# Output copied right behind its place's rounding, and the bias summed from a folded weight, in an attention and two-layer kernel

### What does this kernel compute?

```python
def _attn_ref(q, k, v, agents):
    scale = 1.0 / np.sqrt(q.shape[-1])
    def sm(a, b):
        s = scale * (a @ b.transpose(0, 2, 1))
        s = s - s.max(-1, keepdims=True)
        e = np.exp(s)
        return e / (e.sum(-1, keepdims=True) + 1e-09)
    agent_v = sm(agents, k) @ v
    return sm(q, agents) @ agent_v

def _moe_ref(x, w_in, w_out):
    h = x @ w_in
    g = np.where(h >= 1, h, np.where(h <= -1, 0.0, (h + 1) ** 2 / 4))
    return g @ w_out

def _moe2_ref(x, w_in, w_out, s, b):
    h = x @ w_in
    r = np.maximum(h, 0.0)
    return (s * (r * r) + b) @ w_out
```

### What does the change do?

ScalarE's copy of the output moves from the end of its place to right behind the rounding of the first layer's item there. POOL folds the staged second output weight by four additions (2048 columns to 1024, 512, 256, 128) in the start, and one product instead of 16 forms the bias, now in the first chunk; VectorE copies it at that chunk's end. The scores of the third chunk are made two places earlier in the first chunk, the first items' banks are dealt out in another order, the last of these items uses the bank o, and a few small steps are moved (the rounding and the split of y in the second chunk by a place, one score product ahead of one of the output, one split ahead of a sum).

```diff
--- before.py
+++ after.py
@@ -103,7 +103,7 @@
         o_ps = bank("o")
         job_ps = bank("job")
         y_banks = [y_ps, job_ps]
-        first_banks = [h1_ps[0], h2_ps[0], h1_ps[1], h2_ps[1], h1_ps[2]]
+        first_banks = [h2_ps[1], h1_ps[1], h1_ps[2], h2_ps[0], h1_ps[0]]
 
 
         ident = sb("ident", [128, 128])
@@ -304,15 +305,19 @@
 
             return W_LAST if isinstance(n, int) and n >= (CHUNKS - 1) * TILES else W
 
+        def first_bank(n):
+
+            return o_ps if n == FIRST_ITEMS - 1 else first_banks[n % FIRST_BANKS]
+
         def h1_bank(n, place):
 
             if sharing(n):
-                return first_banks[n % FIRST_BANKS][:, 0:W]
+                return first_bank(n)[:, 0:W]
             return h1_ps[place % H1_BANKS][:, 0:width(n)]
 
         def last_first(bank):
 
-            return max(m for m in range(FIRST_ITEMS) if first_banks[m % FIRST_BANKS] is bank)
+            return max(m for m in range(FIRST_ITEMS) if first_bank(m) is bank)
 
         def h1_before(n):
 
@@ -322,9 +327,12 @@
                 return n - H1_BANKS + 1
             return last_first(h1_ps[n % H1_BANKS]) + 1
 
+        def scores_at(i):
+            return J_SCORES - 2 if first(i) else J_SCORES
+
         def scores_now(i, j):
 
-            return j == J_SCORES and i + 2 < CHUNKS
+            return j == scores_at(i) and i + 2 < CHUNKS
 
         def turns_now(i, j):
 
@@ -332,7 +340,7 @@
 
         def step_of_scores(i, j):
 
-            return j - J_SCORES if i + 2 < CHUNKS else -1
+            return j - scores_at(i) if i + 2 < CHUNKS else -1
 
         def y_bank(c):
             return y_banks[c % 2]
@@ -347,9 +355,6 @@
 
         def after_mlp1(i):
             return isinstance(i, int) and i >= CHUNKS
-
-        def one_mlp(i):
-            return isinstance(i, int) and (i == 1 or i >= CHUNKS)
 
         def at_least(eng, semaphore, count):
             if not isinstance(count, int) or count > 0:
@@ -406,9 +411,11 @@
 
 
         m_parts = [slice(0, 128), slice(128, 512)] + [slice(at, at + 512) for at in range(512, D_FF, 512)]
-        m_banks = [h2_ps[0], h2_ps[1], o_ps, job_ps, o_ps]
+        m_banks = [h2_ps[1], h2_ps[0], o_ps, job_ps, o_ps]
         M_STEPS = [1, 4, 8]
         KEPT = 2
+        FOLDS = 4
+        assert TILES == 1 << FOLDS
         assert len(m_banks) == len(m_parts)
 
         def m_out(n):
@@ -603,18 +610,13 @@
             for n in range(KEPT):
                 make_m(n)
 
-            def sum_w_out2(j):
-
-                if j == 0:
-                    pe.wait_ge(w_out2_loaded, 16)
-                    pe.wait_ge(scales_loaded, 16)
-                    pe.wait_ge(m_split, len(m_parts))
-                share = TILES // MLP2_DELAY
-                for f in range(j * share, (j + 1) * share):
-                    mm = pe.matmul(o_ps[:, 0:WIDE], w_stage[0][:, f * 128:(f + 1) * 128], s_b_cols[:, 1:2].to_broadcast([128, WIDE]),
-                                   start=(f == 0), stop=(f == TILES - 1))
-                if j == MLP2_DELAY - 1:
-                    mm.then_inc(bias_summed, 1)
+            def sum_w_out2():
+
+                pe.wait_ge(w_out2_folded, FOLDS)
+                pe.wait_ge(scales_loaded, 16)
+                pe.wait_ge(m_split, len(m_parts))
+                pe.matmul(o_ps[:, 0:WIDE], w_stage[0][:, 0:128], s_b_cols[:, 1:2].to_broadcast([128, WIDE]),
+                          start=True, stop=True).then_inc(bias_summed, 1)
 
             def y_bank_free(c):
 
@@ -749,7 +751,7 @@
                         pe.wait_ge(g2_used, n)
                     if n == 0:
                         pe.wait_ge(w2_split, 2)
-                        pe.wait_ge(bias_ready, 1)
+                        pe.wait_ge(g1_split, last_first(o_ps) + 1)
                     pe.wait_ge(g2_split, n + 1)
                 if half == 1 and part == 0:
                     pe.wait_ge(o_half_done, n + 1)
@@ -838,8 +840,8 @@
                     score_half(i, phase, 1, 1)
                     h2_half(*at, 0, 2)
                     score_half(i, phase, 1, 2)
+                    score_half(i, phase, 1, 3)
                     o_half(*at, 0, 0)
-                    score_half(i, phase, 1, 3)
                 else:
                     h1_half(*at, 0, 0)
                     o_half(*before, 1, 1)
@@ -881,6 +883,8 @@
                             pe.wait_ge(m_split, 1 + [part.start <= j * 128 < part.stop for part in m_parts].index(True))
 
                         at_least(pe, g1_split, h1_before(n))
+                        if n == FIRST_ITEMS - 1:
+                            pe.wait_ge(bias_ready, 1)
                         h = h1_bank(n, place)
                         pe.matmul(h, m_hi[:, j * 128:(j + 1) * 128], probs_t[:, phase, 0:width(n)], start=True, stop=False)
                         pe.matmul(h, m_lo[:, j * 128:(j + 1) * 128], probs_t[:, phase, 0:width(n)], start=False, stop=True).then_inc(h1_ready, 1)
@@ -913,8 +917,8 @@
                     if turns_now(i, j):
                         pe.wait_ge(y_ready, i)
                         turn_probs(i + 1, job_bank(i))
-                    if isinstance(i, int) and i == 1 and j < MLP2_DELAY:
-                        sum_w_out2(j)
+                    if first(i) and j == scores_at(i):
+                        sum_w_out2()
 
 
                     for lag in second_lags(i, j):
@@ -1031,6 +1035,14 @@
                     for lag in split_lags(i, j):
                         round_g1(i, phase, j, lag)
 
+                    if j == MLP2_DELAY + LAG2 - 1 and chunk(i, phase, -2)[2]:
+                        slot = (phase - 2) % IO_RING
+                        act.wait_ge(g2_used, (i - 1) * TILES)
+
+                        act.wait_ge(out_slot_free[slot], (turns + (phase - 2) // IO_RING) * 16 + 16)
+                        columns = width((i - 2) * TILES)
+                        nc.scalar.activation(out_ring[:, slot, 0:columns], o_ps[:, 0:columns], ACT.Identity, bias=bias_col[:], scale=s_b_cols[:, 0:1]).then_inc(out_ready, 1)
+
                     n2, place2, there2 = item(i, phase, j, TILES + MLP2_DELAY)
                     if there2:
                         act.wait_ge(h2_ready, n2 + 1)
@@ -1045,21 +1057,14 @@
                         at_least(act, g2_split, n2 - WORK_RING + 1)
                         nc.scalar.activation(square2[:, place2 % WORK_RING, 0:width(n2)], relu2[:, place2 % WORK_RING, 0:width(n2)], ACT.Square).then_inc(square2_ready, 1)
 
-                    if step_of_scores(i, j) == 1:
+                    if step_of_scores(i, j) == 1 + first(i):
                         exp_q(i + 2)
                     if turns_now(i, j):
                         keep_probs(i + 1, (phase + 1) % CHUNKS_PER_TRIP, job_bank(i))
-                    if j == (y_step(i) if one_mlp(i) else y_step(i) + 1) and chunk(i, phase, -1)[2]:
+                    if j == (y_step(i) if after_mlp1(i) else y_step(i) + 1) and chunk(i, phase, -1)[2]:
                         columns = width(i * TILES - TILES)
                         act.wait_ge(y_ready, i)
                         nc.scalar.copy(y_hi[:, (phase - 1) % CHUNKS_PER_TRIP, 0:columns], y_sb[:, 0:columns]).then_inc(y_hi_ready, 1)
-                    if j == MLP2_DELAY + LAG2 - 1 and chunk(i, phase, -2)[2]:
-                        slot = (phase - 2) % IO_RING
-                        act.wait_ge(g2_used, (i - 1) * TILES)
-
-                        act.wait_ge(out_slot_free[slot], (turns + (phase - 2) // IO_RING) * 16 + 16)
-                        columns = width((i - 2) * TILES)
-                        nc.scalar.activation(out_ring[:, slot, 0:columns], o_ps[:, 0:columns], ACT.Identity, bias=bias_col[:], scale=s_b_cols[:, 0:1]).then_inc(out_ready, 1)
 
             all_iterations(iteration)
 
@@ -1230,6 +1235,8 @@
             def iteration(turns, phase):
                 i = turns * CHUNKS_PER_TRIP + phase
                 for j in range(TILES):
+                    if i * TILES + j == FIRST_ITEMS:
+                        split_g1(i, phase, j, 2)
                     n, place, there = item(i, phase, j, 1)
                     if there:
                         h = h1_bank(n, place)
@@ -1243,12 +1250,11 @@
                             dve.wait_ge(below_ready, FIRST_ITEMS)
                         make_below(n0, place0)
 
-                    for lag in split_lags(i, j):
-                        split_g1(i, phase, j, lag)
+                    split_g1(i, phase, j, split_lags(i, j)[-1])
                     if first(i) and j in M_STEPS:
                         split_m(KEPT + M_STEPS.index(j))
 
-                    if isinstance(i, int) and i == 1 and j == MLP2_DELAY:
+                    if first(i) and j == TILES - 1:
                         dve.wait_ge(bias_summed, 1)
                         nc.vector.tensor_copy(bias_col[:], o_ps[:, 0:1]).then_inc(bias_ready, 1)
 
@@ -1258,7 +1264,7 @@
                             dve.wait_ge(y_split, i - 1)
```

(21 more changed lines are left out.)

### What did one profiled run look like?

The page is one execution under the profiler, slowest core; times in us unless marked ns, Lnnn a source line. Parts: engine busy times, 40 slices in busy tenths (PEclk is TensorE's granted clock), DMA queues, the critical chain, the costliest instruction groups (busy, mean ns, idle before and its releaser), DMA issues.

```text
span 1098.7 us, 25652 instructions
## 1 busy us (share of the span) xinstructions
PE 1050.9 (96%) x9368; PEld 949.2 (86%) x9368; DVE 900.8 (82%) x1461; ACT 905.9 (82%) x1748; POOL 837.3 (76%) x1222
## 2 busy tenths in 40 slices
PE   8899999999999999999999999999999999999998
PEld 8667988888999998888988888988998998888786
DVE  4786888888888888888888888888888888887866
ACT  3376888888888888888888888888888888888877
POOL 1775887887887887887887887887887888887840
PEclk9898999999999999999999999999999999999999
DMA  9700000000000000000000000000000000000000
GB/s 346 308 14 17 5 24 28 6 23 27 8 21 27 9 20 28 8 21 27 9 20 27 9 20 28 9 20 27 9 20 27 9 20 27 9 11 18 1 11 19
DMA packets 14875, 36.14 MB, mean 33 GB/s; under 512 B 1936, under 2 KB 10912, under 8 KB 14368
## 3 DMA queue, kind: packets, MB, share of 16 engines
q1 hardware_dynamic: 14752, 34.50, 9.1%
HBM read 23.40 MB, written 6.39 MB: 27 GB/s over the span
## 4 chain that ended last, share of the span: by engine, by line
PE 48%; ACT 24%; DVE 15%; issue 8%; DMA 2%; SPq 1%; POOL 1%; ACTq 0%; DVEq 0%; POOLq 0%
PE ps_o L759 11%; PE ps_h L714 11%; ACT sb_g_hi L1016 9%; DVE ps_h L1237 9%; PE ps_h L690 7%; PE ps_job L734 7%; PE ps_y L734 7%; ACT sb_square L1008 6%; ACT sb_square L1046 4%; DVE sb_g_lo L1222 2%; DVE sb_y_lo L1265 2%; ACT sb_out_ring L1062 2%; DVE sb_y L1260 1%; DMA sb_w_stage<-in_moe_w_out 1%; ACT sb_y_hi L1055 1%
## 5 line engine op out<-in xcount | busy, mean ns | idle before, releaser
L1368 POOL TENSOR_TENSOR sb_g_lo<-sb_square,sb_g_hi 128x500 fp32r<-128x500 f32 x376 | 479.6, 1275 | 31.3
L1237 DVE SCALAR_TENSOR_TENSOR ps_h<-sb_square,ps_h 128x500 f32<-128x500 f32 (+1 forms) x400 | 272.0, 680 | 88.4 <-ACT sb_square L1008 83.5
L1016 ACT ACTIVATE sb_g_hi<-ps_h 128x500 fp32r<-128x500 f32 (+1 forms) x400 | 236.3, 591 | 103.8 <-DVE ps_h L1237 103.7
L759 PE MATMUL ps_o<-sb_g_hi,sb_w_out_hi 64*128 64x500 f32 x746 | 290.5, 389 | 30.7 <-ACT sb_out_ring L1062 30.7
L1222 DVE SCALAR_TENSOR_TENSOR sb_g_lo<-ps_h,sb_g_hi 128x500 fp32r<-128x500 f32 (+1 forms) x400 | 270.8, 677 | 35.6 <-ACT sb_g_hi L1016 14.9
L714 PE MATMUL ps_h<-sb_y_hi,sb_w_in_hi 64*128 64x500 f32 x752 | 293.1, 390 | 0.4 <-DVE sb_g_lo L1222 0.3
L714 PE MATMUL ps_h<-sb_y_hi,sb_w_in_lo 64*128 64x500 f32 x752 | 290.2, 386 | 0.0
L714 PE MATMUL ps_h<-sb_y_lo,sb_w_in_hi 64*128 64x500 f32 x752 | 289.9, 386 | 0.0
L759 PE MATMUL ps_o<-sb_g_hi,sb_w_out_lo 64*128 64x500 f32 x746 | 287.5, 385 | 0.0
L759 PE MATMUL ps_o<-sb_g_lo,sb_w_out_hi 64*128 64x500 f32 x746 | 287.3, 385 | 0.0
L1227 DVE TENSOR_SCALAR sb_below<-ps_h 128x500 f32<-128x500 f32 (+1 forms) x376 | 252.6, 672 | 38.7 <-PE ps_h L690 38.7
(11 more groups left out here) (163 smaller groups left out, 2647.1 us busy)
## 6 DMA issues: line engine op xcount, KB each, us to landing
sb_q_ring<-in_q SPq DMA_DIRECT2D x25, 250.0 KB, 2.9
sb_kv_ring<-in_v SPq DMA_DIRECT2D x12, 512.0 KB, 14.3
out<-sb_out_ring SPq DMA_DIRECT2D x24, 250.0 KB, 2.1
sb_kv_ring<-in_k SPq DMA_DIRECT2D x11, 512.0 KB, 10.6
sb_probs_swap<-sb_probs_t SPq DMA_DIRECT2D x48, 95.7 KB
sb_w_stage<-in_moe_w_out SPq DMA_DIRECT2D x2, 1024.0 KB, 12.2
sb_w_stage<-in_moe_w_in SPq DMA_DIRECT2D x1, 1024.0 KB, 17.0
sb_w_in<-in_moe_w_in SPq DMA_DIRECT2D x1, 768.0 KB, 14.7
```

The lines of the kernel that those rows point to most:

```text
L759: mm = pe.matmul(o_ps[:, 0:columns], weights, moving, start=(f == 0 and half == 0 and part == 0), stop=(f == TILES - 1 and half == 1 and p ...
L1016: nc.scalar.activation(g1_hi[:, place % SPLIT_RING, 0:width(n)], h1_bank(n, place), ACT.Relu).then_inc(g1_hi_ready, 1)
L1237: nc.vector.scalar_tensor_tensor(h, square1[:, place % WORK_RING, 0:width(n)], 1.0, h, ALU.min, ALU.add).then_inc(g1_summed, 1)
L1368: nc.gpsimd.tensor_tensor(g2_lo[:, place % SPLIT_RING, 0:columns], square, as_f32(hi), ALU.subtract).then_inc(g2_split, 1)
```

### How fast was the old version?

| | before |
|---|---|
| median of 3 timed runs | 1102.67 us (1098.84 to 1104.17) |
| profiled execution, its own time | 1100.79 us |
| span of the profiled execution | 1098.7 us |
| TensorE busy | 1050.9 us, 96% |
| ScalarE busy | 905.9 us, 82% |
| VectorE busy | 900.8 us, 82% |
| POOL busy | 837.3 us, 76% |
| TensorE busy from 512 to 553 us (one chunk) | 39.63 of 41.00 us |
| chain that ended last | PE 48%, ACT 24%, DVE 15%, issue 8% |

### Faster or slower?

Change in run time: -3.1%.

The changed kernel takes 1068.46 us (median of 4 runs, 1067.39 to 1068.76) against 1102.37 us for the kernel before beside it: ratio 0.9694, 95% interval 0.9669 to 0.972, 33.9 us less. The profiled execution took 1068.6 us, with a span of 1066.5 us; the one before took 1100.79 us, so the two traces differ by 32.2 us and show that much of the 33.9 us between the medians.

What follows compares the result with a forecast made beforehand. The prediction took the loop of ScalarE and VectorE, about 39.8 us per chunk next to TensorE's 39.6, as the bound. About 22 us from the chunks and about 2 us from the start gave 1079 us, range 1070 to 1093.

Steps and rivals of the forecast that it cites:

- The main cause: Middle chunks: with the output copy right behind the rounding, TensorE's 1.27 us wait for the output bank goes.
- the saving per chunk: Middle of the run: 0.9 to 1.1 us of each 40.9 us back, 23 times, about 22 us.
- ScalarE's loop with VectorE: Each chunk after the move: 16 x 2.33 us plus about 2.6 us of extra work, about 39.8 us.
- The tail: Last chunk and after: no term of its own, counted within the 23 equal savings of 0.9 to 1.1 us.
- The start: Start of the run: bias saving against the hold-up by POOL's first fold, together about 2 us gained.
- the bias products: Start: eight places lose their bias share, 0.58 us of TensorE each, half counted, 2 to 3 us gained.
- the fold: Start: POOL's first fold of 1024 columns holds the second chunk's weights up by some 0.6 us.
- The way to a slower end: ScalarE reaches the copy before the bank is complete, delaying relu and squares: 0.4 us more per chunk, about 1112 us.

### Why the prediction missed on the low side

**The main cause, and it was forecast.** The kernel took 1068.46 us where 1079 was forecast, in a range from 1070. ScalarE's copy of the finished output stood behind the relu and two squares of its place, although the output bank had been complete for some 1.7 us, and TensorE, which has one bank for the output, stood still for 1.27 us in a chunk of the middle. With the copy right behind the rounding that wait fell from 30.7 us to 1.6 us over the run, and a chunk from 40.88 to 39.63 us. This one move, made alone, took the kernel from 1100.42 to 1069.74 us; with only this move taken back the changed kernel needed 1099.89 us. The whole change measured 1102.37 to 1068.46 us.

**The step that failed: the saving per chunk was sized too low.** The prediction expected 0.9 to 1.1 us per chunk back, because ScalarE's loop with VectorE would need about 39.8 us beside TensorE's 39.6. TensorE is indeed not what sets the chunk now: leaving out one of the second layer's three partial products (32 of 364 TensorE records per chunk) kept the chunk at 39.65 us. What is left is that loop, in which a place's rounding waits for VectorE's sum and the sum for ScalarE's square; no run changed it by itself. But it needs 39.63 us, not 39.8: sixteen places of 2.32 to 2.33 us make 37.2, and the place with the copy adds 0.65, the places with the next scores and with y about 1.7, the one with the turned weights 0.1. The 39.8 left 1.1 us of 40.9, and the prediction took that as the most, not as the middle. The estimate had carried over the other extras as they stood before, and two of them, the place behind the exponential (2.42 to 2.33 us) and the one with VectorE's copy of y (2.60 to 2.51), shrank by about 0.1 us each once the wait was gone. So the saving was 1.25 to 1.27 us per chunk, 28.0 us over the 22 chunks of the middle, where 22 were forecast for 23.

**The tail was left out.** In the last chunk of the first layer the wait cost more than in the middle: ScalarE's relu waited 2.37 us for TensorE behind the copy, against 1.27 us in a chunk of the middle, and the places after it were slower as well. That chunk fell from 37.74 to 34.72 us, and what follows by 0.45 us: 3.5 us together where the prediction, which counted all chunks alike, had about 1. With 28.0 from the middle that is 31.5 us of the 32.2 that the two traces differ by; the other 1.7 of the 33.9 us is the median of the kernel before lying above its profiled execution, and belongs to no step.

**The start came out near zero, and not by the forecast sum.** The prediction counted 2 us gained, 2 to 3 from the bias products less 0.6 for holding up the second chunk's weights. The two traces show 0.7 us, and the changed kernel with the copy put back measured a ratio of 0.9994 (0.9982 to 1.0006). The term that was sized too low is the fold: while it ran, from 47.68 to 50.02 us, VectorE's product of two SBUF tensors took 1.92 us instead of 0.21 and ended at 50.08. TensorE stood idle 1.90 us behind it, and its granted clock fell to 0.50, the 1.2 GHz level, for the windows from 53 to 60 us. From the start of that product to y's first rounding it is 39.9 us in the changed kernel, 39.8 in the one with the copy put back, 37.8 in the one without a partial product, where the clock was back at 0.96 from 56 to 60 us, 36.8 with the first fold moved later, and 34.4 in both traces of the old start. So the fold's place cost 1.0 to 3.1 us in these traces, not 0.6, and the rest of the new start (the folds as such, the banks, the earlier scores) 2.4 that no run divides. The second chunk, without its bias products, took 38.15 us, against 43.96 and 41.29 in the two traces of the old start, and so gave 5.8 or 3.1 us back. The Trainium skill (SBUF — State Buffer, "SBUF: two separate sides") says that VectorE with two SBUF inputs and a POOL operation that reads SBUF lock each other out for a whole instruction; the product's end 0.06 us behind the fold's agrees. That the clock fell because of the wait is argued, not shown. With the fold moved later the product took 0.21 us and the clock stayed at 1.00, but the time, 1067.28 us with runs from 1066.23 to 1070.02, can't be told from the changed kernel's 1068.46 (1067.39 to 1068.76).

**How far one trace of a start can be trusted.** The kernel before and the one with the copy alone have the same start, and their second rounding of y lies at 126.96 and 125.58 us: VectorE's small product comes 1.28 us earlier in the first, but its second chunk takes 43.96 us against 41.29, and it shows a granted clock of 0.57 from 96 to 103 us where the other has 1.00. So 0.7 us of start between two traces is less than what repeats of one start differ by, and of the second chunk's 5.8 us, 2.7 lie between two traces of the same start. The other 3.1 are near the 2 to 3 that were forecast for the bias products, but hold the new banks too; no run separates them.

**The way to a slower end did not come about.** ScalarE would have had to reach the copy before the bank was complete. In the trace after, the last product into the bank starts at 537.28 us and lasts 0.39, and the copy starts at 538.21 without idle time ahead of it.

### What carries over to other kernels?

When a consumer's buffer has no second copy, the place of its eviction in the evicting engine's queue can be worth more than its duration: a copy of 0.77 us, moved ahead of three instructions, gave back 1.25 us per chunk. Look for the earliest point at which the data are complete and little that is urgent is delayed; here that was worth 31 us without any instruction saved. Size what comes back by the next limit, summed place by place, and count first and last rounds separately, since the same wait can cost more there. Before work is moved to POOL, see what VectorE does in that stretch with two SBUF operands, and who waits for it.

### What was not expected of the hardware?

- A POOL addition of 1024 columns (2.34 us) stretched a small VectorE product of 128x49 from 0.21 us to 1.45, 1.79 and 1.92 us in three kernels that ran it at that time, and in none of the three that did not.
- In each of those three kernels the granted clock of TensorE was 0.50 from 53 to 56 us, behind that wait (TensorE's idle time in the changed kernel was 1.90 us); in the other three it was 1.00 there. Idle time alone doesn't tell when it falls: with the first fold moved later TensorE was busy only 1.84 of the 4 us from 56 to 60 and kept 1.00. In the changed kernel a first-layer product's record lasts 0.62 us at that level and 0.39 us at the full one.
- TensorE showed 39.60 of 39.60 us busy and was not the limit: with one partial product left out the chunk took 39.65 us.
